# Attention and two feed-forward layers: the score tile shared by two heads in float32 from 64x64 groups, and another order of the engines' lists

### What does this kernel compute?

```python
def attention(q, k, v, tau):
    scores = scale * np.matmul(q, k.transpose(0, 1, 3, 2))       # 576 x 576 per head
    thresh = np.max(scores, axis=-1, keepdims=True) - tau
    scores = np.where(scores >= thresh, scores, -1000000000.0)
    scores = scores - np.max(scores, axis=-1, keepdims=True)
    attn = np.exp(scores)
    attn = attn / (np.sum(attn, axis=-1, keepdims=True) + 1e-09)
    return np.matmul(attn, v)

h = x @ w_in;  g = h * np.tanh(softplus(h));  y = g @ w_out      # 512 -> 2048 -> 512
out = ((y @ w_a) * (y @ w_b)) @ w_out2                           # 512 -> 1536 -> 512
```

### What was edited?

The mixed tile no longer uses `q_t`, `k_hi` and `k_lo`. Its scores come from `qk_raw` in float32: five matmuls, each with 64 partitions of contraction and 64 output rows, in four groups (which half of the partitions is read, by which head is written). No zeros are multiplied, and `q_t` has no zero columns. GpSimd now also scales the 64 rows of q of pair 0 for it. Since `qk_raw` is read by TensorE, the load of pair p waits for the mixed tile of pair p-2 in place of GpSimd's split.

The lists of the four engines for two pairs are rewritten: transposes, products with v, evacuations and splits stand at other places; VectorE's list is written out tile by tile; GpSimd's `normalise` is cut in two, and its first part (`sums`) stands ahead of the split. ScalarE's and GpSimd's q splits cover 512 columns in place of 576. The rest of the two written lists of TensorE and ScalarE is of the same kind as the part shown.

```diff
         LEFT = SEQ % P
-        ZERO_A = 4 * P + LEFT
-        BQ = ZERO_A + P
+        FULL = 4 * P
 
...
             for p in range(2, PAIRS):
-                if p == 2:
-                    sp.wait_ge(s_loA, 2)
-                sp.wait_ge(s_lo, 4 * (p - 2) + 2)
+                sp.wait_ge(s_S, TILES * (p - 2) + 5)
                 load_qk(p)
...
                 n = TILES * p + t
                 if n == 0:
-                    pe.wait_ge(s_zero, 4)
+                    pe.wait_ge(s_zero, 2)
                     pe.wait_ge(s_loA, 2)
                 elif t == 0:
                     pe.wait_ge(s_lo, 4 * p)
                 elif t == 4:
+                    if p == 0:
+                        pe.wait_ge(s_scaleA, 1)
                     pe.wait_ge(s_lo, 4 * p + 2)
                 if n > START:
                     pe.wait_ge(s_mask, n - 1)
@@ -223,16 +223,17 @@
                     pe.wait_ge(s_mask, n - 2)
                 q, khi, klo = q_t[p % 2], k_hi[p % 2], k_lo[p % 2]
                 if t == 4:
+                    raw = qk_raw[p % 2]
                     for half in range(2):
-                        o = scores_in(n)[:, half, :]
+                        rows = slice(half * HD, (half + 1) * HD)
                         for h in range(2):
-                            z = q[:, 4 * P:5 * P] if h == 0 else q[:, 5 * P:6 * P]
+                            z = raw[rows, h, 0, FULL:SEQ] if h == 0 else raw[rows, h, 0, 0:LEFT]
                             for a, b, k0 in tail_of(h, half):
-                                pe.matmul(o[:, a:b], z, khi[:, h, k0:k0 + b - a], start=h == 0, stop=False)
-                                last = pe.matmul(o[:, a:b], z, klo[:, h, k0:k0 + b - a], start=False, stop=h == 1 and b == HALF)
+                                last = pe.matmul(scores_in(n)[h * HD:(h + 1) * HD, half, a:b], z,
+                                                 raw[rows, h, 1, k0:k0 + b - a], start=True, stop=True)
                 else:
                     h, b = t // 5, t - 5 * (t // 5)
-                    q0 = P * b + h * (BQ + LEFT)
+                    q0 = h * FULL + b * P
                     for half in range(2):
                         o, cols = scores_in(n)[:, half, 0:HALF], slice(half * HALF, (half + 1) * HALF)
                         pe.matmul(o, q[:, q0:q0 + P], khi[:, h, cols], start=True, stop=False)
...
                 score(m, 0)
                 transpose(m - 2, 9)
                 score(m, 1)
+                transpose(m - 2, 10)
                 values(m - 2, 0)
-                transpose(m - 2, 10)
                 score(m, 2)
                 transpose(m - 1, 0)
                 score(m, 3)
...
                 if w == 0:
-                    act.activation(q_t[p % 2][:, h * BQ:h * BQ + SEQ], qk_raw[p % 2][:, h, 0, :], ACT.Copy,
+                    act.activation(q_t[p % 2][:, h * FULL:(h + 1) * FULL], qk_raw[p % 2][:, h, 0, h * LEFT:h * LEFT + FULL], ACT.Copy,
                                    scale=SCALE).then_inc(s_hi, 1)
...
-                evacuate(m - 2, 9)
                 exp_tile(m, 0)
                 exp_tile(m, 1)
+                evacuate(m - 2, 9)
                 evacuate(m - 2, 10)
                 split_hi(m + 1, 0, 0)
-                split_hi(m + 1, 1, 0)
+                exp_tile(m, 2)
                 evacuate(m - 1, 0)
-                exp_tile(m, 2)
                 exp_tile(m, 3)
                 evacuate(m - 1, 1)
+                split_hi(m + 1, 1, 0)
                 evacuate(m - 1, 2)
...
-            def two_tiles(p, t, first=None, then=None, last=None):
-
-                a, b = (p, t), (p, t + 1) if t + 1 < TILES else (p + 1, 0)
-                row_max(*a)
-                threshold(*a)
-                if first is not None:
-                    inverse(*first)
-                row_max(*b)
-                if then is not None:
-                    inverse(*then)
-                mask(*a)
-                threshold(*b)
-                mask(*b)
-                if last is not None:
-                    inverse(*last)
+            def two_pairs(m):
+
+                row_max(m, 0)
+                threshold(m, 0)
+                row_max(m, 1)
+                mask(m, 0)
+                threshold(m, 1)
+                mask(m, 1)
+                row_max(m, 2)
+                threshold(m, 2)
+                row_max(m, 3)
+                mask(m, 2)
+                threshold(m, 3)
+                inverse(m - 1, 1)
+                mask(m, 3)
...
             for i in range(2):
-                dve.memset(q_t[i][:, ZERO_A:BQ].bitcast(f32), 0.0).then_inc(s_zero, 1)
                 dve.memset(ptail[i][:, SEQ:PTW], 0.0).then_inc(s_zero, 1)
...
-                two_tiles(m, 0, first=(m - 1, 1))
-                two_tiles(m, 2)
-                two_tiles(m, 4, then=(m, 0))
-                two_tiles(m, 6)
-                two_tiles(m, 8, last=(m, 1))
-                two_tiles(m + 1, 1)
-                two_tiles(m + 1, 3)
-                two_tiles(m + 1, 5, first=(m + 1, 0))
-                two_tiles(m + 1, 7)
+                two_pairs(m)
             inverse(PAIRS - 1, 1)
 
...
-                q, q_hi = qk_raw[p % 2][:, h, 0, :], q_t[p % 2][low, h * BQ:h * BQ + SEQ]
+                q, q_hi = qk_raw[p % 2][:, h, 0, :], q_t[p % 2][low, h * FULL:(h + 1) * FULL]
                 pool.wait_ge(s_hi, n + 2)
                 pool.tensor_tensor(k_lo[p % 2][:, h, :], qk_raw[p % 2][:, h, 1, :], k_hi[p % 2][:, h, :].bitcast(f32),
                                    ALU.subtract).then_inc(s_lo, 1)
                 pool.tensor_scalar(q, q, SCALE, 1.0, ALU.mult, ALU.mult).then_inc(s_scale, 1)
                 pool.wait_ge(s_lo, n + 1)
                 pool.wait_ge(s_scale, n // 2 + 1)
-                pool.tensor_tensor(q_hi, qk_raw[p % 2][low, h, 0, :], q_hi.bitcast(f32), ALU.subtract).then_inc(s_lo, 1)
+                pool.tensor_tensor(q_hi, q[low, h * LEFT:h * LEFT + FULL], q_hi.bitcast(f32), ALU.subtract).then_inc(s_lo, 1)
...
-            def normalise(p, late):
+            def sums(p, late):
...
+            def normalise(p, late):
+                if p < 0:
+                    return
+                part = slice(4, TILES) if late else slice(0, 4)
                 pool.wait_ge(s_den, 4 * p + 2 * late + 2)
                 pool.wait_ge(s_rinv, 2 * p + late + 1)
...
+            tail = qk_raw[0][:, 0, 0, FULL:SEQ]
+            pool.wait_ge(s_loA, 2)
+            pool.tensor_scalar(tail, tail, SCALE, 1.0, ALU.mult, ALU.mult).then_inc(s_scaleA, 1)
+            for m in range(0, PAIRS, 2):
+                sums(m - 1, 1)
                 normalise(m - 1, 1)
+                sums(m, 0)
                 split_lo(m + 1, 0)
                 normalise(m, 0)
+                sums(m, 1)
                 split_lo(m + 1, 1)
+                normalise(m, 1)
+                sums(m + 1, 0)
+                split_lo(m + 2, 0)
+                normalise(m + 1, 0)
+                split_lo(m + 2, 1)
```

More of the change, by code:

```diff
@@ L69, in build @@
                 k_lo[i] = sb1(f"k_lo{i}", [P, 2, SEQ], f32r)
-            qk_raw = [sb1(f"qk_raw{i}", [P, 2, 2, SEQ]) for i in (1, 0)][::-1]
+            qk_raw = [sb1(f"qk_raw{i}", [P, 2, 2, SEQ]) for i in range(2)]
             S = [ps1(f"S{i}", [P, 2, 512]) for i in range(2)]
@@ L98, in build @@
         s_qk0, s_hiA, s_loA = [sem("s_qk0A"), sem("s_qk0B")], sem("s_hiA"), sem("s_loA")
+        s_scaleA = sem("s_scaleA")
         s_S, s_max, s_thr, s_exp, s_mask = (sem(n) for n in ("s_S", "s_max", "s_thr", "s_exp", "s_mask"))
@@ L293, in two_pairs @@
                 score(m, 3)
+                transpose(m - 1, 1)
                 values(m - 2, 1)
-                transpose(m - 1, 1)
                 transpose(m - 1, 2)
@@ L300, in two_pairs @@
                 values(m - 2, 2)
+                values(m - 2, 3)
+                score(m, 6)
                 transpose(m - 1, 4)
-                score(m, 6)
+                score(m, 7)
+                values(m - 2, 4)
                 transpose(m - 1, 5)
-                score(m, 7)
-                values(m - 2, 3)
-                values(m - 2, 4)
                 transpose(m - 1, 6)
@@ L310, in two_pairs @@
                 score(m + 1, 0)
+                transpose(m - 1, 8)
                 values(m - 1, 0)
-                transpose(m - 1, 8)
                 transpose(m - 1, 9)
                 score(m + 1, 1)
-                transpose(m - 1, 10)
                 score(m + 1, 2)
                 values(m - 1, 1)
+                transpose(m - 1, 10)
                 transpose(m, 0)
@@ L321, in two_pairs @@
                 score(m + 1, 4)
+                transpose(m, 2)
                 values(m - 1, 2)
-                transpose(m, 2)
                 score(m + 1, 5)
@@ L326, in two_pairs @@
                 score(m + 1, 6)
-                values(m - 1, 3)
                 transpose(m, 4)
                 transpose(m, 5)
+                values(m - 1, 3)
                 score(m + 1, 7)
```

(111 more changed lines are left out.)

### What did one profiled run look like?

How to read it: one execution, slowest core, us unless ns; L and a number is a source line. 1 busy time by engine, 2 the same in 40 slices (tenths; PEclk the granted TensorE clock), 3 DMA queues, 4 the chain that set the end, 5 groups by cost and what they waited for, 6 DMA issues and landing times.

```text
span 1172.6 us, 18509 instructions
## 1 busy us (share of the span) xinstructions
PE 1136.2 (97%) x6648; PEld 1030.9 (88%) x6648; DVE 699.8 (60%) x1471; ACT 559.1 (48%) x1083; POOL 299.1 (26%) x346
## 2 busy tenths in 40 slices
PE   4899999999899999999999999999999999999998
PEld 4677777776699999999999999999999999999997
DVE  6888888888698878878788895331121121211211
ACT  4888888888665545444444555432121221211211
POOL 5988888987100000000000014630000000000000
PEclk8999999999999999999999999999999999999999
DMA  6343343222421000000000012410000000000000
GB/s 155 70 104 80 77 105 85 76 60 87 153 63 46 1 1 1 0 0 0 0 0 0 10 36 65 125 55 27 1 27 0 0 27 0 16 11 0 28 1 27
DMA packets 32044, 47.45 MB, mean 40 GB/s; under 512 B 5872, under 2 KB 15088, under 8 KB 31984
## 3 DMA queue, kind: packets, MB, share of 16 engines
q1 hardware_dynamic: 31504, 46.09, 14.5%
q10 hardware_dynamic: 480, 0.59, 0.2%
HBM read 41.94 MB, written 4.72 MB: 40 GB/s over the span
## 4 chain that ended last, share of the span: by engine, by line
PE 74%; ACT 1%; DVE 1%; issue 0%; DMA 0%; DVEq 0%; ACTq 0%
PE YB L343 6%; PE YB L344 6%; PE YB L345 6%; PE HB L343 6%; PE HB L344 6%; PE HB L345 6%; PE AB L343 4%; PE OB L411 4%; PE BB L345 4%; PE OB L410 4%; PE AB L344 4%; PE BB L344 4%; PE AB L345 4%; PE BB L343 4%; PE OB L409 4%; PE XO L280 1%
## 5 line engine op out<-in xcount | busy, mean ns | idle before, releaser
L899 DVE TENSOR_TENSOR bc<-AB,bc 128x384 f32<-128x384 f32 x72 | 40.1, 557 | 262.0 <-ACT bc L702 262.0
L928 POOL TENSOR_TENSOR W<-stage,W 128x512 fp32r<-128x512 f32 x39 | 53.0, 1381 | 432.9 <-ACT W L491 432.8
L702 ACT ACTIVATE bc<-BB 128x384 f32<-128x384 f32 x72 | 35.3, 490 | 262.6 <-PE BB L345 259.7
L343 PE MATMUL YB<-g_hi,W 128*128 128x384 f32 x384 | 130.1, 339 | 4.3 <-DVE g_lo L816 4.3
L345 PE MATMUL YB<-g_hi,W 128*128 128x384 f32 x384 | 129.9, 338 | 0.0
L343 PE MATMUL HB<-x_hi,W 128*128 128x384 f32 x384 | 129.8, 338 | 0.0
L344 PE MATMUL YB<-g_lo,W 128*128 128x384 f32 x384 | 129.8, 338 | 0.0
L344 PE MATMUL HB<-x_lo,W 128*128 128x384 f32 x384 | 129.5, 337 | 0.0
L345 PE MATMUL HB<-x_hi,W 128*128 128x384 f32 x384 | 129.5, 337 | 0.0
L736 DVE TENSOR_REDUCE nmax<-S 128x1 f32<-128x576 f32 x139 | 104.6, 752 | 15.2 <-PE S L232 9.1
L758 DVE SCALAR_TENSOR_TENSOR prob<-S,thr,e_sb 128x576 f32<-128x576 f32 x123 | 100.4, 816 | 13.4 <-ACT e_sb L503 5.8
(11 more groups left out here) (94 smaller groups left out, 2658.5 us busy)
## 6 DMA issues: line engine op xcount, KB each, us to landing
stage<-w SPq DMA_DIRECT2D x68, 256.0 KB, 2.7
qk_raw<-qkT SPq DMA_DIRECT2D x32, 288.0 KB, 3.9
v_sb<-v SPq DMA_DIRECT2D x16, 320.0 KB, 2.9
out<-xT SPq DMA_DIRECT2D x18, 256.0 KB, 2.6
qk_raw<-qkT SPq DMA_DIRECT2D x30, 144.0 KB, 3.4
qk_raw<-qkT SPq DMA_DIRECT2D x30, 128.0 KB, 3.7
qk_raw<-qkT SPq DMA_DIRECT2D x30, 16.0 KB, 3.5
qk_raw<-qkT ACTq DMA_DIRECT2D x2, 144.0 KB, 5.6
```

What stands on the lines that cost most here:

```text
L343: pe.matmul(o, w_hi, m_hi, start=first, stop=False)
L928: pool.tensor_tensor(w_slot(at, 1), stage[stage_of[q]][:], w_slot(at, 0).bitcast(f32), ALU.subtract).then_inc(s_wlo, 1)
```

### What were the times without the change?

| | before |
|---|---|
| median of 3 runs | 1174.15 us (1173.81 to 1175.03) |
| profiled execution, its own time | 1174.8 us |
| span of its trace | 1172.6 us |
| PE busy | 1136.2 us, 97% |
| PE weight load busy | 1030.9 us, 88% |
| DVE / ACT / POOL busy | 699.8 / 559.1 / 299.1 us |
| mean granted TensorE clock | 0.99 |

### Faster or slower?

Run time went down by 1.3%.

The changed kernel takes 1160.17 us (median of 4 runs, 1159.93 to 1160.24) against 1174.59 us of the kernel before (4 runs, 1173.81 to 1176.63). It is faster by 14.4 us, 1.2% by the two medians. The ratio on record is 0.9872, with a 95% interval of 0.9858 to 0.9886.

What follows compares the result with a forecast made beforehand. The prediction took TensorE to bound attention. From 1174.15 us it took off 9.3 us for the mixed tile and added 1 us for waits, giving about 1166 us, range 1157 to 1173.5 us.

Steps and rivals of the forecast that it cites:

- TensorE bounds attention, so that time taken off its path counts: Attention, 120 to 180 us: TensorE sets the pace, busy 58.05 of 60 us, so the mixed tile's saving is on the path.
- The five float32 matmuls take one turn of 0.56 us and a little, about 0.65 us: Mixed tile: row halves overlap as well as column halves, so it costs about 0.65 us where it held TensorE 1.23 us.
- That gives 0.58 us a pair, 9.3 us in all: Mixed tile in attention: the shorter tile saves 0.58 us a pair, 9.3 us over 16 pairs.
- The saving by shorter waits and the loss to VectorE's closeness are roughly equal, with 1 us more lost: New lists in attention: fewer TensorE mask waits, about 1 us a pair, against new ones from VectorE; net 1 us lost.
- The later load of q and k costs nothing: Load of q and k in attention: it has some six tiles' time left and should cost nothing.
- The layers move forward with the end of attention: Layers behind attention: they start earlier by what attention gains; no further gain or loss was given.
- The strongest way to a slower kernel: row halves that do not overlap, and lists that hold scores up: Attention: the tile saves nothing and VectorE delays scores some 0.2 us a pair, ending about 1177 us; slower given 0.08.

### Why was the prediction right on the side and the range, and where it missed?

The main cause of the measured outcome is that TensorE, which sets the pace in attention, has less to do and stands less: two pairs take 32.73 us in place of 35.00 us. Of the 2.27 us, 1.24 us are the two mixed tiles (1.23 and 1.32 us before, 0.65 and 0.66 us after), and 0.80 us is idle time (0.91 to 0.11 us). Over thirteen pairs of the steady part this is 15.5 us: 8.0 us in the rows of the mixed tiles, which the change itself made shorter, and 7.5 us outside them, which are put down to the new lists without a run that shows it. The start adds 1.2 us, the transition to the layers takes 3.9 us, and the layers give 1.4 us, which leaves 14.2 us.

- *TensorE bounds attention, so that time taken off its path counts.* Right. It is busy for 34.09 of 35.00 us before, and for 32.62 of 32.73 us after.
- *The five float32 matmuls take one turn of 0.56 us and a little, about 0.65 us.* Right in size: 0.65 us in the steady part. One turn means that all four groups run at once, the two halves of the contraction too. The same columns with full contraction take 1.12 us, and the starts of the records agree: four start within 0.03 us in the mixed tile, two in the group with v. No run isolates it.
- *That gives 0.58 us a pair, 9.3 us in all.* Right within what the rows allow: 0.58 us where transposes follow, 0.67 us where a product with v followed, 8.0 us over thirteen tiles. The last tile gives 0.67 us more, and the first two 2.2 us, of which waits took a part back. It left out that weight loads wait 0.17 us when the 64x64 form is entered, of which the trace does not show how much TensorE pays.
- *The saving by shorter waits and the loss to VectorE's closeness are roughly equal, with 1 us more lost.* This is the step that failed, and it is why the forecast of 1166 us was too high. The prediction read 12.3 us of mask waits in 220 us, about 1 us a pair, and set an equal loss against them, though no row showed one. What the traces show in place of it: outside the mixed tile two pairs gain 1.03 us, about 7.5 us in the steady part. VectorE at 93% did not hold TensorE up: no PE row waits for a mask between 60 and 255 us, and the weight loads' waits for masks (11.5 us, 7.9 us before) were nearly all hidden. The prediction looked at TensorE's waits for masks alone. The waits of before stood mostly in ScalarE, 23.8 us for transposed blocks with exps queued behind them (6.3 us after), and in GpSimd, 8.6 us for masks. That their end gave the 7.5 us is argued from the traces.
- *The later load of q and k costs nothing.* Right: no engine waits for such a load between 60 and 255 us.
- *The layers move forward with the end of attention.* Not in full. The last mixed tile starts 16.7 us earlier and the first `YB` matmul only 12.8 us earlier. The wait of 3.10 us for an evacuation, behind weight splits that waited for their loads, and the low clock after it, are the loss. The forecast had no term for the transition. A shorter low clock behind it gives 1.4 us back.
- *The strongest way to a slower kernel: row halves that do not overlap, and lists that hold scores up.* Neither came: 0.65 us a tile, and idle time fell.

Two terms were missed with opposite signs, about 7.5 us gained outside the mixed tile where 1 us of loss was forecast, and 2.5 us lost in the transition (with what the layers gave back) where nothing was. The range of 1157 to 1173.5 us held 1160.17 us with some luck: without the second miss the time would have been about 1157.7 us, close to its lower end.

### What carries over to other kernels?

Where several engines work through fixed lists, read the waits of all of them before giving a new order a value. An engine off the limit that stands for one item also holds up every item behind it in its list, and the limit pays: here ScalarE's waits for transposed blocks fell from 23.8 to 6.3 us in 195 us, together with most of TensorE's idle time (0.91 to 0.11 us in two pairs). The two go together; which part of the change did it was not separated.

A list made for the steady part has to be looked at again in its last round, where the filler between a producer and its user is gone: the order that has work between GpSimd's sums and its use of `rinv` in the loop left GpSimd waiting 3.67 us in the last pair (1.58 us before), and TensorE stood 3.10 us behind it for an evacuation.

A tile that two heads share, filled up with zeros where the other head's rows are, can be cheaper as four 64x64 groups in float32 (0.65 us) than over all 128 rows with twice the columns in split float32r (1.23 us). The condition here was a head dimension of 64, and both halves of the partitions holding the same q and k.

### What the rows showed of the hardware that was not expected

- A float32 tile with 1152 output columns in 64x64 groups takes 0.65 us, about half of the 1.23 us that the split float32r form with its 2304 columns took.
- In 64x64 groups four float32 matmul records start within 0.03 us and are at work at once; in 128x64 groups two are. The time to the next records differs little (0.23 to 0.32 us, and 0.28 to 0.32 us, by the edges of the stretches).
- Granted clock and speed do not go together at the start. Between 15.61 and 30.90 us the changed kernel's granted clock is 1.00, yet its mixed tile takes 1.17 us there and 0.65 us later; in the kernel before the clock of about the same stretch (15.28 to 30.65 us) is 0.63. The length of a known row is the safer sign there. What makes the record differ was not found.
- After 3.10 us of idle time, TensorE's next product with v took 2.19 us against 1.19 us, and the one after it (at 283.87 us) 1.19 us again: the clock was at the lower of its two levels, 1.2 GHz (granted clock 0.50 from 281.04 to 283.16 us), and was back at the upper one at 283.87 us.
